# Transposes of a chunk's end keys moved to behind the expert products of the chunk ahead

## What was changed

For every chunk from the fifth on, `transpose_keys` is issued in slot 8 of the chunk ahead, behind its expert products, and no longer in slot 3 of its own chunk, behind the scores. It writes the PSUM bank `TB` in place of `KT`. ScalarE's copy `take_keys` goes from slot 4 to slot 1, and the scores wait for that copy, since they write `TB` too. The first four chunks keep their order.

```diff
         def keys_of(b, m):
-            return TB if first(b, m) else KT
+            return KT if first(b, m - 1) and not first(b, m) else TB
...
             def item(b, m, s):                      # ScalarE
                 if exists(b, m):
-                    if s == 4:
+                    if s == (4 if first(b, m - 1) else 1):
                         take_keys(b, m)
...
                 if s == 3:                          # TensorE
                     wait(pe, dve_he, chunks(b, m, 2))
                     scores(b, m)
-                    transpose_keys(b, m)
+                    if first(b, m - 1):
+                        transpose_keys(b, m)
...
                 if s == 8:
                     expert_in(b, m)
+                    if exists(b, m + 1):
+                        if m % CPB < CPB - 1:
+                            wait(pe, dve_state, states(b, m))
+                        transpose_keys(b, m + 1)
...
             def scores(b, m):
 
-                if m % CPB > 0 and not first(b, m):
+                if first(b, m - 1) and not first(b, m):
                     wait(pe, dve_state, states(b, m - 1))
+                elif not first(b, m):
+                    wait(pe, act_keT, chunks(b, m, 1, 1))
```

## The computation

```python
for t in range(S):
    cur = np.einsum('bhd,bhe->bhde', u[None] * kt, vt)
    y[:, :, t] = np.einsum('bhd,bhde->bhe', rt, state + cur)
    state = wt[:, :, :, None] * state + np.einsum('bhd,bhe->bhde', kt, vt)
...
x = y.transpose(0, 2, 1, 3).reshape(3072, 384)
h = x @ w_in1                                   # 384 -> 1024
solu = h * softmax(h)
x = (layer_norm(solu) * g_ln) @ w_out1          # 1024 -> 384
h = x @ w_in2                                   # 384 -> 2048
out = np.maximum(0.01 * h, h) @ w_out2          # 2048 -> 384
```

## Where the time went without the edit

| | |
|---|---|
| time, median of 3 executions | 829.51 us (829.47 to 829.66) |
| the profiled execution's own time | 823.23 us |
| its span | 821.3 us |
| PE busy | 786.5 us (96%) |
| DVE busy | 515.9 us (63%) |
| ACT busy | 342.2 us (42%) |
| POOL busy | 172.9 us (21%) |

### Its profile

The page is one execution under the profiler, slowest core; times in us unless marked ns, Lnnn a source line. Parts: engine busy times, 40 slices in busy tenths (PEclk is TensorE's granted clock), DMA queues, the critical chain, the costliest instruction groups (busy, mean ns, idle before and its releaser), DMA issues.

```text
span 821.3 us, 12133 instructions
## 1 busy us (share of the span) xinstructions
PE 786.5 (96%) x4624; PEld 738.1 (90%) x4624; DVE 515.9 (63%) x1026; ACT 342.2 (42%) x676; POOL 172.9 (21%) x202
## 2 busy tenths in 40 slices
PE   3999978989999999999999999999999999999996
PEld 2768878979999999998999999999999989999996
DVE  7887977656656666476566667666765666453332
ACT  3575444343343443444434434334433343334332
POOL 6424223131212112112212221122122122000000
PEclk9999989999999999999999999999999999999999
DMA  8950220230220310203202202203112030000000
GB/s 233 310 187 1 59 58 1 58 87 1 58 58 2 87 34 25 59 3 85 58 1 58 56 33 59 57 2 87 32 27 59 1 88 30 1 0 30 2 1 33
DMA packets 18849, 43.52 MB, mean 53 GB/s; under 512 B 2272, under 2 KB 14688, under 8 KB 18400
## 3 DMA queue, kind: packets, MB, share of 16 engines
q1 hardware_dynamic: 15136, 34.81, 17.0%
q10 hardware_dynamic: 3648, 7.87, 2.8%
HBM read 37.95 MB, written 4.72 MB: 52 GB/s over the span
## 4 chain that ended last, share of the span: by engine, by line
PE 78%; ACT 1%; DVE 0%; issue 0%; POOL 0%; ACTq 0%; POOLq 0%
PE BANKS L1133 54%; PE MISC L1133 20%; PE BANKS L1308 2%; PE MISC L1157 1%; PE MISC L1150 1%; ACT LN L624 0%; DVE RL L962 0%; DVE Rraw L955 0%; ACT RH L689 0%; ACT Rraw L685 0%; DVE X2L L979 0%; POOL rstd L520 0%; ACT X2H L706 0%; ACT OUT L712 0%; POOL nbias L522 0%
## 5 line engine op out<-in xcount | busy, mean ns | idle before, releaser
L685 ACT ACTIVATE Rraw<-BANKS 128x384 f32<-128x384 f32 x128 | 62.9, 492 | 237.2 <-PE BANKS L1133 237.0
L955 DVE TENSOR_TENSOR Rraw<-BANKS,Rraw 128x384 f32<-128x384 f32 x128 | 71.1, 556 | 137.9 <-ACT Rraw L685 137.8
L1133 PE MATMUL BANKS<-RH,W4H 128*128 128x384 f32 x384 | 135.0, 351 | 0.9 <-DVE RL L962 0.8
L1133 PE MATMUL BANKS<-X2H,W3H 128*128 128x384 f32 x384 | 130.4, 340 | 0.2 <-DVE X2L L979 0.2
L1133 PE MATMUL BANKS<-RH,W4L 128*128 128x384 f32 x384 | 130.4, 339 | 0.0
L1133 PE MATMUL BANKS<-RL,W4H 128*128 128x384 f32 x384 | 130.0, 339 | 0.0
L1133 PE MATMUL BANKS<-X2L,W3H 128*128 128x384 f32 x384 | 129.4, 337 | 0.0
L1133 PE MATMUL BANKS<-X2H,W3L 128*128 128x384 f32 x384 | 129.2, 337 | 0.0
L689 ACT ACTIVATE RH<-Rraw 128x384 fp32r<-128x384 f32 x128 | 67.2, 525 | 83.3 <-DVE Rraw L955 83.3
L824 DVE RECIPROCAL ki<-att 112x128 f32<-112x128 f32 x96 | 89.1, 937 | 0.3 <-issue 0.3
L962 DVE TENSOR_TENSOR RL<-Rraw,RH 128x384 fp32r<-128x384 f32 x128 | 67.9, 531 | 22.5 <-ACT RH L689 22.5
(11 more groups left out here) (137 smaller groups left out, 1503.2 us busy)
## 6 DMA issues: line engine op xcount, KB each, us to landing
att<-rkw SPq DMA_DIRECT2D x48, 288.0 KB, 4.9
out<-OUT SPq DMA_DIRECT2D x8, 576.0 KB, 6.3
rtok<-r_tok SPq DMA_DIRECT2D x22, 192.0 KB, 4.9
ktok<-k_tok SPq DMA_DIRECT2D x22, 192.0 KB, 4.9
vtok<-v_tok SPq DMA_DIRECT2D x22, 192.0 KB, 4.9
W3raw<-w_in ACTq DMA_DIRECT2D x1, 3072.0 KB, 14.3
W4raw<-w_out ACTq DMA_DIRECT2D x1, 3072.0 KB, 17.9
W1raw<-w_in SPq DMA_DIRECT2D x1, 1536.0 KB, 10.7
```

The costliest lines, as they stand in the source:

```text
L685: nc.scalar.activation(Rraw[:, fp % 2, :], PR[fp % 2][:, 0:ST], ACT.Copy, scale=0.01).then_inc(act_slope, 1)
L955: nc.vector.tensor_tensor(Rraw[:, fp % 2, :], PR[fp % 2][:, 0:ST], Rraw[:, fp % 2, :], ALU.max).then_inc(dve_relu, 1)
L1133: return nc.tensor.matmul(dst, lhsT, rhs, start=start, stop=stop, skip_group_check=True)
```

## Expected

The prediction took TensorE as full behind the opening, with its waits in the opening. Its terms, -3.4 (waits) - 2.3 (clock) + 1.7 (separate transposes) = -4.0 us, gave 825.7 us, range 823.3 to 828.8.

## Measured

Faster: a run takes 0.51% less time than it did.

| | before | after |
|---|---|---|
| time, median of 20 executions | 829.33 us (823.34 to 830.19) | 824.42 us (817.58 to 829.32) |
| ratio after / before | | 0.9949 (95% interval 0.9930 to 0.9968) |
| span of the profiled execution | 821.3 us | 823.7 us |
| its own time | 823.23 us | 827.27 us |

A forecast was written before the change was run, and what follows sets the result against it.

The forecast's parts named there:

- ScalarE makes the copy late only because it stands behind a normalisation: Opening: the copy of transposed keys, queued behind a normalisation, holds TensorE 3.81 and 2.51 us; the change makes it steps earlier.
- The masks release TensorE soon after: Opening: with the copy early, two mask operations (1.28 and 1.27 us) are the next release, so some wait remains.
- 3.4 us of the two waits stay saved: Opening, before two chunks' attention products: 3.4 us saved of waits of 3.81 and 2.51 us, leaving 1.8 and 0.9 us.
- 2.0 + 1.9 - 2 x 0.3: Opening: savings of 2.0 and 1.9 us at the two waits, less some 0.3 us each for VectorE's chain moving later.
- 0.64 us: Opening: TensorE was to start after half of the masks' 1.28 us, at about 105.0 and 137.8.
- The 0.3 us by which the masks were to come later: Opening: four transposes ahead of products that the next step's scaling needs delay VectorE's chain and masks some 0.3 us each.
- The clock gives back 2.3 us more: Behind both opening waits: about 3.4 and 1.7 us lost to clock; second dip gone, first smaller, some 2.3 us saved.
- Transposes on their own cost 0.085 us a chunk, 1.7 us: In 20 chunks: scores and transposes no longer share one cost after float32 work; each pays 0.085 us, 1.7 us in all.
- The 0.26 us behind the transposes: The first product behind a float32 group starts the next one 0.26 us later, not 0.175 us.

## Review

### Why the prediction was right in size, and where two of its terms were wrong

The prediction was 825.7 us, 4.0 us faster; the kernel takes 824.4 us, 4.9 us faster by the medians and 4.2 us by the ratio. The main cause of the gain is two things of near equal size: TensorE's waits in the opening (the first stage of the second expert, where the attention of several chunks shares a step) shrank by 3.05 us in all, and the 18 later chunks take 2.7 us less of TensorE's time. With the new order in the fifth and sixth chunk alone the kernel took 824.7 us and its span was 3.6 us shorter than before, with it in the later chunks alone 827.4 us and 2.6 us, against 828.3 us before.

- "ScalarE makes the copy late only because it stands behind a normalisation; the change moves it to idle time": right. With that copy alone moved ahead of the normalisation, and the transposes left in their place, the kernel took 823.8 us.
- "The masks release TensorE soon after; 3.4 us of the two waits stay saved": right in kind, a little high (its own terms, 2.0 + 1.9 - 2 x 0.3, give 3.3 us). The waits went from 3.81 and 2.51 us to 2.48 and 1.28 us (2.56 us saved), and with three others the idle time of these places from 9.71 to 6.66 us. TensorE starts 0.95 us behind the start of the masks, not 0.64 us. The 0.3 us by which the masks were to come later did not show at the first of the two places: counted from the fourth chunk's expert products they start at 18.03 us, and at 18.05 us before, and TensorE starts behind them 1.7 us sooner (18.98 against 20.71 us), where 2.0 us had been said.
- "The clock gives back 2.3 us more": too high. The clock lost 9.7 us of a span before and 8.7 us after, on the mean of 23 and 20 executions. Behind waits of 2.5 and 1.3 us the clock fell again: 0.63 over 14 us and 0.84 over 10.4 us in the profiled execution. Filling the waits with products brought 1.00 there and 815.7 us, so the clock was the largest thing to be had, and this change left nearly all of it.
- "Transposes on their own cost 0.085 us a chunk, 1.7 us": this step failed, in its sign. The 0.26 us behind the transposes was read rightly, but the group before them had its own price that stayed the same: scores cost 0.18 us at their end whether transposes or a product follow. Over the 16 places behind the opening the seams that were lost and made add up to 0.0 us. What the step left out is, first of all, the pace: in the chunk looked at, 54 products behind the expert products came every 0.1767 us before and every 0.1732 us after. From the second to the last second-expert stage 565.56 us became 562.89 us, 1.1 us of it by the pace of the 384-column products, 0.6 us by five short holds of TensorE that are gone, at the ends of the stages of the first expert's output (pairs of products 0.25 to 0.31 us apart before; ScalarE's copy of the keys stood there directly ahead of the activation whose result the products read), and 1.0 us in float32 products and transposes; with the opening's waits filled in both orders, 818.6 us became 815.7 us. Why more stretches are fast in the new order stays open.
- Not in the sum at all: time outside the span. It was 1.8 to 2.0 us in all executions of before that have both numbers and 3.3 to 4.1 us in those of after. So 6.2 us less of span (826.2 to 820.0, means) gave only 4.4 us less time by the means. With the new order only in the opening it was 1.9 to 2.0 us, only in the later chunks 2.7 to 3.6 us, and with the waits filled 1.9 to 2.0 us again, but 3.3 to 4.1 us with the new order and four of VectorE's weight splits moved behind the masks, without filling. What it is stays open; no run was made for it. It takes 1.8 of the 2.7 us of span by which the whole change is ahead of the opening's part alone, so the two had nearly the same time.
- Not in the sum either: the last stage, which has no attention and the same code. In the profiled executions it took 51.54 us before and 52.42 us after, 0.9 us more. Kernels with either order show either value, so it isn't shown to belong to the change.

The sum of what was measured is -3.05 (waits) - 2.67 (later chunks) - 1.0 (clock) + 0.9 (last stage) = -5.8 us of span, where the means have -6.2, and with + 1.8 (outside the span) -4.0 us, where the means have -4.4. The first two and the fourth come from one execution each, so 0.4 us that no term has is no surprise. That the forecast was also -4.0 is in good part luck: a gain of 2.7 us stood where it had a cost of 1.7, and against these 4.4 us stood 1.3 us of clock that did not come, 0.35 us of waits, 0.9 us in the last stage and 1.8 us outside the span.

### What to carry to other kernels

When one engine is full, look for its few waits by their length and ask whether the granted clock falls behind them: here throwaway products in three waits of 6.4 us together gave back 7.1 us of lost clock, more than the whole change (4.9 us). When work is moved, price both of its seams, the one that it leaves and the one that it makes, from the starts of neighbours. And compare profiles from a landmark onward where single executions vary by more than the effect.

### What the runs showed of the hardware that was not expected

- At the full granted clock the same float32r product of 384 columns comes every 0.1733 or every 0.1767 us, for tens to hundreds of products on end, and in every such stretch of ten or more that was counted (six stages, twelve kernels) the pace changed only at float32 work. The last stage has none: it took 51.54 or 51.55 us in before and in six of the other kernels, and 52.41 to 52.44 us in after and in four others. The difference of 0.9 us is 288 products times 0.0033 us. The same order of work can have either (51.54 us with the later chunks alone in the new order, 52.42 us with all of them). What sets it is open; adding transposes of 112 or of 128 rows sped up the products behind them alike. Each kernel was profiled once, so whether a kernel keeps its value from one execution to the next isn't shown. The Trainium skill, "TensorE: Matmul & The Clock Gate", section "Back-to-back issue gap", gives N / 2.4 + 2.5 ns for products without the weight loads between them; the estimate by it is 162.5 ns for 384 columns. The same section says that with a weight load for each product this formula counts too much at large N, and this case does not agree: it has 173 to 177 ns with a weight load for each product, and two values.
- Behind the 12 us of waiting at the start TensorE ran its first products in twice their time until about 30 us (5.49 us in after against 2.84 us in before for the same six), while the granted clock of those stretches is recorded as 1.00. With 24 products put into that wait it did not happen in five executions. So the record of the clock shows nothing of this slow stretch, and the durations do.
- In the kernel with four of VectorE's weight splits moved behind the masks, which so came sooner, the clock stayed at its upper level (2.4 GHz) behind waits of 0.7 and 1.7 us, and fell behind one of 3.2 us. In the kernel after it fell behind waits of 2.5, 1.3 and 2.6 us. These are single executions: the lost clock of one kernel differs between its executions (mean granted clock 0.982 to 0.992 in after), so they give no limit for the length of a wait.
